# Two-scale attention with two feed-forward layers: the second layer's first product by Strassen's algorithm, in 24 steps of seven products

## The diff under test

Layer two's first product becomes Winograd's form of Strassen's algorithm. The operands are cut in halves: the hidden features (2 x 1024) and the features of y (2 x 256) of the weights, the features and the tokens of y. A pass (PASSES = 3) takes two groups, 768 tokens; a step (JOINS = 8 a pass, STEPS = 24) takes 128 hidden features of either half, so it makes four corners of h, each 128 x 384, which took four hidden blocks before. With A for the weights and B for y,

The core of the diff:

```diff
-NJ = GROUPS * FC2
-LAG = 3
+PASSES = GROUPS // 2
+JOINS = FC2 // 2
+STEPS = PASSES * JOINS
+COLS = 2 * P
...
+A11, A12, A22, S1, S2, S3, S4 = range(7)
+B11, B21, T2, T1, T3, B22, T4 = range(7)
+PRODUCTS = ((A11, B11, False), (A12, B21, False), (S2, T2, True), (S1, T1, False), (S3, T3, True), (S4, B22, True),
+            (A22, T4, True))
+P1, P2, P6, P5, P7, P3, P4 = range(7)
+CORNERS = ((0, 0), (1, 1), (0, 1), (1, 0))
+UNITS = (2, 2, 1, 2, 2, 1, 2)
...
+def stream_order(s):
+    return (0, 1, 3, 2) if s < STEPS - 1 else (0, 1, 2, 3)
...
+        def product_ps(s, k):
+            return ps[:, (s + k) % 2, 0:GTOK]
...
+            def load_w(s):
+                sp.wait_ge(product_ready, 7 * (s - 1))
+                sp.wait_ge(w_stored[s % 2], DMA * (JOINS // 2))
+                sp.dma_start(w_parts[s % 2][:].bitcast(F32).rearrange("p w n c f -> p (w n c f)"),
+                             kept[s % JOINS]).then_inc(w_loaded[s % 2], DMA)
...
+            def make_w(p, part):
...
+                a, b, op = {S1: (raw[:, 3], raw[:, 2], ALU.add), S2: (made[:, S1], raw[:, 0], ALU.subtract),
+                            S3: (raw[:, 0], raw[:, 3], ALU.subtract),
+                            S4: (raw[:, 1], made[:, S2], ALU.subtract)}[part]
+                nc.gpsimd.tensor_tensor(made[:, part], a, b, op).then_inc(w_made, 1)
...
+            def make_y(q, part):
...
+                if part == T1 and q == 1:
+                    pool.wait_ge(w_lo_ready, 2 * JOINS)
+                    pool.wait_ge(x2_copied, 4 * KC)
+                if part == T1 and q == 2:
+                    pool.wait_ge(y_lo_ready, 7 * q)
+                    pool.wait_ge(x2_copied, 6 * KC)
...
+                a, b = {T1: (b12, b11), T2: (b22, y_raw(q, T1)), T3: (b22, b12), T4: (b21, y_raw(q, T2))}[part]
+                nc.gpsimd.tensor_tensor(y_raw(q, part), a, b, ALU.subtract).then_inc(y_made, 1)
...
+            for s in range(STEPS):
+                q = s // JOINS
+                if q and s % JOINS == 0:
+                    for part in (T3, B22, T4):
+                        split_y(q, part)
+                if s + 1 < JOINS:
+                    for part in (S1, S2, S3, S4):
+                        make_w(s + 1, part)
+                if q + 1 < PASSES and s % JOINS == JOINS - 2:
+                    for part in (T1, T3, T2, T4):
+                        make_y(q + 1, part)
+                if q + 1 < PASSES and s % JOINS == JOINS - 1:
+                    for part in (B11, B21, T2, T1):
...
+            def copy_part(s, product):
+                act.wait_ge(product_ready, 7 * s + product + 1)
+                if product == P1:
+                    need(act, corner_added, 3 * (s - 1) + 2)
+                elif product == P6:
+                    need(act, corner_added, 3 * s)
+                else:
+                    act.wait_ge(corner_added, 3 * s + 1)
+                nc.scalar.activation(part[product == P6][:], product_ps(s, product), ACT.Copy).then_inc(part_copied, 1)
...
+            def copy_corner(s):
+                act.wait_ge(product_ready, 7 * s + P4 + 1)
+                need(act, hcos_ready, 4 * s)
+                nc.scalar.activation(h[3][:], product_ps(s, P4), ACT.Copy).then_inc(corner_copied, 1)
...
+                    to_turns(s - 1, 3)
+                    cosine(s - 1, 2)
+                copy_part(s, P1)
+                if j == 1 and q:
+                    copy_out(q - 1, 3)
...
+                    split_g(s - 1, 1)
+                    cosine(s - 1, 3)
+                if s + 1 < JOINS:
+                    split_w(s + 1, False)
+                if q and j == 0:
+                    split_y(q, T3)
+                if s:
+                    split_g(s - 1, 2)
+                to_turns(s, 0)
+                if s:
+                    split_g(s - 1, 3)
+                if j == 1 and q:
+                    copy_out(q - 1, 4)
+                copy_part(s, P6)
+                if s == 0:
+                    copy_x2(GROUPS - 1, 1)
+                if s + 1 < JOINS:
+                    split_w(s + 1, True)
+                if q and j == 0:
+                    split_y(q, B22)
+                if j == JOINS - 1 and q + 1 < PASSES:
+                    split_y(q + 1, B11)
+                if j == 1 and q:
+                    copy_out(q - 1, 5)
+                copy_part(s, P5)
+                cosine(s, 0)
+                if 2 <= s <= 5:
+                    split_wo(s + 2)
+                if q and j == 0:
+                    split_y(q, T4)
+                if j == JOINS - 1 and q + 1 < PASSES:
+                    split_y(q + 1, B21)
+                    split_y(q + 1, T2)
+                split_g(s, 0)
+                to_turns(s, 1)
+                if s == 0:
+                    copy_x2(GROUPS - 1, 2)
+                if j == JOINS - 1 and q + 1 < PASSES:
+                    split_y(q + 1, T1)
+                to_turns(s, 2)
+                copy_corner(s)
+                if j == 0 and q:
+                    copy_out(q - 1, 0)
+                    copy_out(q - 1, 1)
+                cosine(s, 1)
+                if s == 0:
+                    copy_x2(GROUPS - 1, 3)
+            s = STEPS - 1
+            to_turns(s, 3)
+            cosine(s, 2)
...
+            def add_corner(s, k):
+                product = (P2, P7, P3)[k]
+                dve.wait_ge(product_ready, 7 * s + product + 1)
+                dve.wait_ge(part_copied, 3 * s + (1, 3, 2)[k])
+                nc.vector.tensor_tensor(h[k][:], product_ps(s, product), part[k == 2][:], ALU.add).then_inc(corner_added, 1)
...
-                nc.vector.tensor_tensor(turn[s % 2][:], hT_ps[s % 4], turn[s % 2][:],
-                                        ALU.mult).then_inc(hcos_ready, 1)
...
+                nc.vector.tensor_tensor(turn[n % 3][:], h[k][:], turn[n % 3][:], ALU.mult).then_inc(hcos_ready, 1)
...
+                    times_cos(s - 1, 1)
+                    fraction(s - 1, 3)
+                    times_cos(s - 1, 2)
+                    split_g(s - 1, 1)
+                add_corner(s, 0)
+                if s:
+                    times_cos(s - 1, 3)
+                    split_g(s - 1, 2)
+                fraction(s, 0)
+                if s:
+                    split_g(s - 1, 3)
+                if s + 1 < JOINS:
+                    split_w(s + 1, False)
+                    split_w(s + 1, True)
+                times_cos(s, 0)
+                add_corner(s, 1)
+                split_g(s, 0)
+                if 2 <= s <= 5:
+                    split_wo(s + 2)
+                add_corner(s, 2)
+                fraction(s, 1)
+                fraction(s, 2)
...
+            def product(s, k):
+                q = s // JOINS
+                a, b, adds = PRODUCTS[k]
+                if k == P1 and s == 0:
+                    pe.wait_ge(u_ready, TILES - 1)
+                elif k == P1:
+                    pe.wait_ge(corner_added, 3 * s)
+                elif k == P2:
+                    need(pe, corner_copied, s)
+                elif k == P6:
+                    pe.wait_ge(part_copied, 3 * s + 1)
+                elif k == P5:
+                    pe.wait_ge(corner_added, 3 * s + 1)
+                elif k == P7:
+                    pe.wait_ge(part_copied, 3 * s + 2)
+                elif k == P3:
+                    pe.wait_ge(part_copied, 3 * s + 3)
+                else:
+                    pe.wait_ge(corner_added, 3 * s + 2)
+                if s < JOINS and k in (P1, P6):
+                    pe.wait_ge(w_lo_ready, 2 * s + (1 if k == P1 else 2))
+                elif s >= JOINS and k == P1:
+                    pe.wait_ge(w_loaded[s % 2], DMA * ((s - JOINS) // 2 + 1))
+                if s % JOINS == 0:
+                    pe.wait_ge(y_lo_ready, 7 * q + k + 1)
+                w = w_parts[s % 2]
+                for c in range(2):
+                    for m, n in ((0, 0), (0, 1), (1, 0)):
+                        last = nc.tensor.matmul(product_ps(s, k), w[:, m, a, c, :], y_parts[:, n, b, c, :],
+                                                start=(not adds and c == 0 and m == 0 and n == 0),
+                                                stop=(c == 1 and m == 1), skip_group_check=adds)
+                last.then_inc(product_ready, 1)
...
+            units = [(s, k, t) for s in range(STEPS) for k in stream_order(s) for t in range(3)]
+            pieces = [(c, some) for c in range(1, KC) for some in (range(0, 3), range(3, 6), range(6, FC1))]
+            for s in range(STEPS):
+                at = 4 * 3 * (s - 1) - 3
+                for k, count in enumerate(UNITS):
+                    product(s, k)
+                    if s == 0:
+                        for c, some in pieces[9 * k // 7:9 * (k + 1) // 7]:
+                            down(GROUPS - 1, c, some)
+                    for n in range(max(at, 0), max(at + count, 0)):
+                        out_unit(*units[n])
+                    at += count
```

(2 more changed lines are left out.)

497 lines of the change are left out of this document (284 added, 213 removed).

## What the kernel has to compute

```
def _moe_ref(x, w_in, w_out, g_ln):        # layer one, d_ff = 1024
    h = x @ w_in
    e = np.exp(h - np.max(h, axis=-1, keepdims=True))
    solu = h * (e / (np.sum(e, axis=-1, keepdims=True) + 1e-09))
    ...                                    # ln: solu less its mean, over its deviation, times g_ln
    return ln @ w_out

def _moe2_ref(x, w_in, w_out):             # layer two, d_ff = 2048
    h = x @ w_in
    g = h * np.cos(h)
    return g @ w_out
```

## Where the time went without the edit

| | us |
|---|---|
| median of 3 runs | 718.33 (717.76 to 718.47) |
| profiled execution, own time | 717.65 |
| its span, first to last instruction | 715.9 |
| TensorE busy in the span | 703.8 |
| VectorE, ScalarE, GpSimd busy | 391.6, 357.6, 167.8 |

### Profiler output for the unedited kernel

The page is one execution under the profiler, slowest core; times in us unless marked ns, Lnnn a source line. Parts: engine busy times, 40 slices in busy tenths (PEclk is TensorE's granted clock), DMA queues, the critical chain, the costliest instruction groups (busy, mean ns, idle before and its releaser), DMA issues.

```text
span 715.9 us, 12836 instructions
## 1 busy us (share of the span) xinstructions
PE 703.8 (98%) x4923; PEld 625.9 (87%) x4927; DVE 391.6 (55%) x742; ACT 357.6 (50%) x747; POOL 167.8 (23%) x257
## 2 busy tenths in 40 slices
PE   7899999999999999999999999999999999999998
PEld 4677888889888989999999999999999999999996
DVE  7989964655552424149774464446444644554462
ACT  5768864664653545447564343434434343434343
POOL 6988764554322221100100010001000100100010
PEclk9999999999999999999999999999999999999999
DMA  9942422222008000300001000100010010001001
GB/s 310 348 137 74 146 74 74 73 73 74 23 2 352 1 0 1 118 1 1 0 1 45 0 1 1 46 0 1 1 44 1 1 44 0 0 0 44 0 0 44
DMA packets 10180, 38.63 MB, mean 54 GB/s; under 512 B 1296, under 2 KB 1296, under 8 KB 9488
## 3 DMA queue, kind: packets, MB, share of 16 engines
q1 hardware_dynamic: 10128, 37.92, 15.0%
HBM read 33.20 MB, written 4.72 MB: 53 GB/s over the span
## 4 chain that ended last, share of the span: by engine, by line
PE 95%; DVE 3%; issue 1%; POOL 1%; ACT 0%; POOLq 0%
PE ps L1273 28%; PE ps L1288 28%; PE ps L1149 14%; PE ps L1180 14%; PE ps L1164 2%; PE ps L1121 2%; PE ps L1059 1%; PE ps L1107 1%; PE ps L1188 1%; PE ps L1096 1%; PE ps L1081 1%; PE ps L1052 1%; DVE xT L878 1%; PE ps L1071 1%; PE ps L1085 0%
## 5 line engine op out<-in xcount | busy, mean ns | idle before, releaser
L1273 PE MATMUL ps<-y_hi,wi 128*128 128x384 f32 x768 | 212.2, 337 | 0.0
L1273 PEld LDWEIGHTS ps<-y_hi,wi 128*128 128x128 f32 x768 | 140.4, 188 | 4.4 <-issue 0.3
L1008 DVE TENSOR_SCALAR whole<-turn 128x384 f32<-128x384 f32 x96 | 46.1, 480 | 159.5 <-ACT turn L770 159.4
L1273 PE MATMUL ps<-y_lo,wi 128*128 128x384 f32 x384 | 128.9, 336 | 0.0
L770 ACT ACTIVATE turn<-ps,quarter 128x384 f32<-128x384 f32 x96 | 55.7, 580 | 144.5 <-PE ps L1273 144.5
L1288 PE MATMUL ps<-wo_hi,g_lo 128*128 128x512 f32 x288 | 113.9, 396 | 0.0
L1288 PE MATMUL ps<-wo_lo,g_hi 128*128 128x512 f32 x288 | 113.7, 395 | 0.0
L539 POOL TENSOR_TENSOR y_lo<-xT,y_hi 128x1536 fp32r<-128x1536 f32 x7 | 24.6, 3514 | 379.8 <-ACT y_hi L665 379.8
L1288 PE MATMUL ps<-wo_hi,g_hi 128*128 128x512 f32 x288 | 111.9, 389 | 0.0
L1180 PE MATMUL ps<-ln_hi,w_split 128*128 128x384 f32 x384 | 102.1, 339 | 0.0
L775 ACT ACTIVATE turn<-turn 128x384 f32<-128x384 f32 x96 | 50.5, 526 | 74.5 <-DVE turn L1011 74.5
(11 more groups left out here) (101 smaller groups left out, 938.3 us busy)
## 6 DMA issues: line engine op xcount, KB each, us to landing
qk_in<-in_qk SPq DMA_DIRECT2D x16, 586.0 KB, 3.8
vblk<-in_v_blocks SPq DMA_DIRECT2D x16, 384.0 KB, 5.2
v<-in_v_rows SPq DMA_DIRECT2D x16, 288.0 KB
result<-o_sb SPq DMA_DIRECT2D x18, 256.0 KB, 2.1
raw_i<-in_w_in SPq DMA_DIRECT2D x1, 4096.0 KB, 12.5
raw<-in_w SPq DMA_DIRECT2D x4, 512.0 KB, 7.4
raw<-in_w SPq DMA_DIRECT2D x2, 1024.0 KB, 6.8
raw_o<-in_w_out SPq DMA_DIRECT2D x1, 2048.0 KB, 8.7
```

What stands on the lines that cost most here:

```text
L1008: nc.vector.tensor_scalar(whole[s % 2][:], turn[s % 2][:], ROUND, -ROUND, ALU.add, ALU.add).then_inc(whole_ready, 1)
L1273: last = nc.tensor.matmul(hT_ps[s % 4], wi[:, j, w, part], x[y][:, c, :], start=(c == 0 and w == 0 and x is y_hi), stop=(c == KC - 1 and w ...
```

## Timing with the edit

The kernel now needs 3.3% less time.

Four executions of the changed kernel took 693.31 to 697.5 us, median 695.34; beside them the kernel before had a median of 718.4. The ratio is 0.9665 (95%: 0.9608 to 0.9722): faster. The profiled execution took 697.5 us, its span is 695.7.

A forecast was written before the change was run, and what follows sets the result against it. TensorE's matmul stream was taken to bound layer two: 717.65 - 25.2 (matmuls removed) + 3.9 (wait in step 9) = 696.35, plus 0.7 as a median, gives 697.1 us; range 692.3 to 704.5.

The forecast's parts named there:

- Removed: Layer two's hidden matmuls go from 1152 to 1008; 144 at 0.175 us each save 25.2 us, the whole gain.
- The walk of the step: A layer-two step takes TensorE 15.7 us; two PSUM banks are handed over with least slack 2.3 us, so plain steps never wait.
- Weights: Storing split weights to DRAM and reloading them takes 5.5 us against 17 us available: hidden, and traffic does not slow matmuls.
- The place and mechanism of step 9: GpSimd's four sums hold up VectorE; TensorE waits some 1.6 us ahead of P6 and 2 us ahead of P5.
- 7.4 - 1.2 - 2.3 = 3.9 us: Cost of make_y(2): four GpSimd sums of 7.4 us, less VectorE's 1.2 us idle and 2.3 us slack, exposed in step 9.
- Does a stop of TensorE cost clock too? So no: TensorE idled 5.8 us in the first 30 with granted clock 1.00, so a wait was taken to cost no clock.
- make_y(1): GpSimd's 7.4 us of sums from step 6 into step 7: 1.6 us exposed on paper, taken as 0.
- the weights' sums: GpSimd sums at the start of steps 0 to 6 hold VectorE 2.9 us; 0.3 us over four times, within slack: nothing.
- entry and exit: Start and end of layer two: entry costs 0, at most 2 us; exit costs 0.
- Rival 2: GpSimd's sums of weights also show, 0.6 us in each of steps 0 to 6, 4.2 us in all; 701.3; chance 0.22.
- Rival 3: Slower: the two PSUM banks bind in every step; lateness of 3.6 us would give 31 us more, 728; chance 0.05.
- rival 1: Nothing of GpSimd's work is exposed, VectorE keeps its turn; 693.2 us; chance 0.27.

The follow-up runs named there:

- doubled P1: Changed kernel with product P1's six matmuls issued twice in every step; tail 440.87 us, median 719.85 us, ratio to the kernel before 0.9983.
- the form without the four sums in a row: Changed kernel with the third pass's four GpSimd sums spread over steps 10 to 13, one a step; tail 415.93 us against 417.02, median 695.32.
- first dose of four: Step 18 of the changed kernel with four extra 768-column GpSimd subtractions in each of steps 18 to 22; tail 432.20 us against 417.02, median 709.22.
- stop of 6.15 us: TensorE's wait in the changed kernel with each of the third pass's four GpSimd sums made twice; tail 425.59 us against 417.02, median 703.68.
- dose of four small ones: Changed kernel with four extra 256-column GpSimd subtractions in each of steps 18 to 22; tail 416.98 us against 417.02, median 694.76.
- bunched: Changed kernel with output units between a step's products set to 3, 0, 0, 0, 0, 0, 9; tail 445.21 us against 417.02, median 722.56.

## Afterwards

### Why the prediction was right, and where it wasn't

- **Removed: right.** -25.2 was forecast; the doubled P1 prices it at 24.94, and 0.80 comes from elsewhere. TensorE's rate was the whole of the gain, as said.
- **The walk of the step: right.** Steps of 15.68 us from P1 to P1 (forecast 15.7) with TensorE full, no wait in steps 10 to 13 and 18 to 22. VectorE was busy 9.03 us of one, ScalarE 7.73, where 9.8 and 8.8 were forecast: back to back their instructions overlap in the records, starting 0.47 us apart for the 0.56 taken. The addition from PSUM took 0.557 us (0.56).
- **Weights: right on the path, low in size.** 7.4 us for a reload where 5.5 was estimated, hidden; traffic without effect.
- **The place and mechanism of step 9: right.** VectorE and GpSimd take turns, P6 stands for ScalarE's copy, P5 is slowed behind it; P6 was to wait 1.6 us and waited 0.68, P5 was to wait 2 us, and only its weight loads waited, 0.4.
- **The size of step 9: wrong.** The step that failed is "7.4 - 1.2 - 2.3 = 3.9 us"; it measured 1.09. Against the form without the four sums in a row, in which add_corner 0 started 3.88 us behind P1's first matmul (448.38 behind 444.50), it started 7.06 behind it (452.67 behind 445.61): 3.2 us late, where the sum had 7.4 - 1.2 = 6.2. I had VectorE stand still for GpSimd's whole time. In fact it ends one instruction in each turn: four turns are four instructions done, worth 1.7 us of its own time. The single instruction in the earlier trace rows, held until a single one of GpSimd had ended, fits both readings; only a row of several tells them apart. And instructions that follow one another take 0.39 to 0.47 us, not their 0.55, so it had more idle time to catch up in than 1.2 us. The slack of 2.3 us was right: in the first dose of four, VectorE's addition came 4.3 us later behind P1 than in a plain step (8.02 us for 3.68), and P5 started 2.0 us late.
- **"Does a stop of TensorE cost clock too? So no": wrong as a rule**, without effect here, as the stop was short. The stop of 6.15 us brought the lower clock and cost 2.3 us more, the five of 1.84 us did so three times, at 1.5 us each; those of 0.20 and 0.68 us never did. The profile of the changed kernel has it in the first 30 us already: from 20 to 30 us TensorE was idle for 3.2 us, with a granted clock of 0.83.
- **make_y(1), the weights' sums, entry and exit: 0, as taken.** No product of steps 0 to 7 waited. Rival 2 (0.6 us a step) failed because small sums cost small turns: 4 x 0.45 us, as the dose of four small ones shows in steps 18 to 22. Rival 3 failed too; in plain steps the banks cost 0.2 us even when bunched.
- **The sum.** The tail was forecast to lose 25.2 - 3.9 = 21.3 us and lost 24.65. The profiled execution came out at 697.5 against 696.35 all the same, because its head was 4.45 us later: two errors that cancelled, 696.35 - 3.35 + 4.45 = 697.45. Over all executions (695.34 and 696.27, beside 718.4 and 721.56) the change is worth 23.1 to 25.3 us. The time fell within the range, and the median of 695.34 lies 1.8 us below the 697.1; that it lies that near is in part the luck of the head. The forecast's mechanism was right and its size too large, and rival 1 (nothing exposed), by which the tail loses 25.2 us, 0.55 from what it lost, was nearer there than the forecast, 3.35 from it.
